# Low parts of q and k on VectorE, and the routing maximum between two operand sets of GpSimd

### What is the reference?

```python
B, H, S, D = 4, 8, 576, 64          # attention, window 128
scores = q @ k.T / sqrt(D);  scores = where(mask, scores + bias, -1e9)
attn = softmax(scores);  x = (attn @ v) as [N=2304, 512]

logits = x @ w_gate                  # N x 8
logits = logits - logits.max()       # the maximum over all tokens and experts
P = exp(logits)
for _ in range(8):
    P /= P.sum(1, keepdims=True) + 1e-09
    P /= P.sum(0, keepdims=True) + 1e-09
    P *= N / E
out = sum_e P[:, e] * (relu(x @ w1[e]) @ w2[e])   # 8 experts, hidden 1024

h = out @ w_in;  y = (h * cos(h)) @ w_out         # hidden 2048
```

### Which lines change?

GpSimd's `split_pair` (both high and both low parts of q and k of one block) becomes `round_pair`, which makes the high parts only; the low parts are subtracted on VectorE, at its stage g = 0 of the block before. With the time that this frees on GpSimd, operands (0,5) and (0,6) move a block earlier and (1,0), (1,1), (1,2) into the attention loop. The maximum over partitions stands after set 1 and ahead of set 2. SyncE's order of stores and loads follows. On VectorE the preparation at the start is put in another order.

```diff
@@ -189,8 +189,8 @@
 
         v_in = [sem("v_in0"), sem("v_in1")]
         k_in, q_in = [sem("k_in0"), sem("k_in1")], [sem("q_in0"), sem("q_in1")]
-        k_high, k_low, q_high, qk_split = sem("k_high"), sem("k_low"), sem("q_high"), sem("qk_split")
-        q_high0, q_split0 = sem("q_high0"), sem("q_split0")
+        k_high, q_high, qk_split = sem("k_high"), sem("q_high"), sem("qk_split")
+        q_high0 = sem("q_high0")
         const_step, bias_ok = sem("const_step"), sem("bias_ok")
         consts, v_ones, mix_clear = sem("consts"), sem("v_ones"), sem("mix_clear")
         scored, biased, exped = sem("scored"), sem("biased"), sem("exped")
@@ -242,7 +242,8 @@
             return sum(slot[4] for slot in pt_slots(g))
 
 
-        PIECES = {10: ((0, 0), (0, 1)), 11: ((0, 2),), 12: ((0, 3),), 13: ((0, 4),), 14: ((0, 5),), 15: ((0, 6),)}
+        PIECES = {10: ((0, 0), (0, 1)), 11: ((0, 2),), 12: ((0, 3),), 13: ((0, 4), (0, 5)), 14: ((0, 6), (1, 0), (1, 1)),
+                  15: ((1, 2),)}
 
         block = ctx.enter_context(nc.Block())
 
@@ -319,11 +320,13 @@
             sp.wait_ge(qk_split, BLOCKS)
             for i in (P1, P2, P6, P3, P5):
                 load_slot(0, 0, i, built=0)
-            store_operand(1, 0)
+            store_operand(1, 3)
             sp.wait_ge(biased, ALL)
             load_slot(0, 0, P7, built=0)
             load_slot(0, 0, P4, built=0)
-            for q in range(1, PRODUCTS):
+            for i in (P1, P2, P5):
+                load_slot(1, 1, i, built=1)
+            for q in range(4, PRODUCTS):
                 store_operand(1, q)
                 load_slot(1, 1, BUILD[q - 1], built=1)
             load_slot(1, 1, P4, built=1)
@@ -476,64 +479,52 @@
                 nc.gpsimd.tensor_tensor(staged[:, g % 2, 1, :, :], src, staged[:, g % 2, 0, :, :].bitcast(F32),
                                         ALU.subtract).then_inc(op_ok, 1)
 
-            def split_pair(m):
-
+            def round_pair(m):
 
                 buf = m % 2
                 if m >= 2:
                     pool.wait_ge(scored, 3 * (m - 1))
                 pool.wait_ge(k_in[buf], 16 * (m // 2 + 1))
                 nc.gpsimd.tensor_copy(k_hi[:, buf, :], k_raw[:, buf, :]).then_inc(k_high, 1)
-                pool.wait_ge(k_high, m + 1)
-                nc.gpsimd.tensor_tensor(k_lo[:, buf, :], k_raw[:, buf, :], k_hi[:, buf, :].bitcast(F32),
-                                        ALU.subtract).then_inc(k_low, 1)
-                if m == 0:
-                    pool.wait_ge(k_low, 1)
-                    pool.wait_ge(q_split0, 1)
-                    pool.sem_inc(q_high, 1)
-                    pool.sem_inc(qk_split, 1)
-                    return
-                pool.wait_ge(q_in[buf], 16 * (m // 2 + 1))
-                nc.gpsimd.tensor_copy(q_hi[:, buf, :], q_raw[:, buf, :]).then_inc(q_high, 1)
-                pool.wait_ge(k_low, m + 1)
-                pool.wait_ge(q_high, m + 1)
-                nc.gpsimd.tensor_tensor(q_lo[:, buf, :], q_raw[:, buf, :], q_hi[:, buf, :].bitcast(F32),
-                                        ALU.subtract).then_inc(qk_split, 1)
-
-
-            split_pair(0)
+                if m:
+                    pool.wait_ge(q_in[buf], 16 * (m // 2 + 1))
+                    nc.gpsimd.tensor_copy(q_hi[:, buf, :], q_raw[:, buf, :]).then_inc(q_high, 1)
+
+
+            round_pair(0)
             nc.gpsimd.memset(vv[:, :, :, :, D:DV], 1.0).then_inc(v_ones, 1)
             nc.gpsimd.memset(wg_pad[:, :, :], 0.0).then_inc(const_step, 1)
             pool.wait_ge(wg_in, 16)
             pool.wait_ge(const_step, 5)
             nc.gpsimd.tensor_copy(wg_pad[:, :, 0:E], wg_raw[:, :, :]).then_inc(wg_ok, 1)
-            split_pair(1)
+            round_pair(1)
             w1_sums(0)
-            split_pair(2)
+            round_pair(2)
             for i in (P1, P2, P6):
                 w1_slot(0, i)
-            split_pair(3)
+            round_pair(3)
             for i in (P3, P5, P7):
                 w1_slot(0, i)
-            split_pair(4)
+            round_pair(4)
             w1_slot(0, P4)
-            split_pair(5)
-            split_pair(6)
+            round_pair(5)
+            round_pair(6)
             for c in (0, 1):
                 w2_chunk(0, c)
-            split_pair(7)
+            round_pair(7)
             for c in (2, 3):
                 w2_chunk(0, c)
             for m in range(8, BLOCKS):
-                split_pair(m)
+                round_pair(m)
                 for n, q in PIECES.get(m, ()):
                     make_operand(n, q)
-            for n in range(1, PAIR_TILES):
-                for q in range(PRODUCTS):
-                    make_operand(n, q)
+            for q in range(3, PRODUCTS):
+                make_operand(1, q)
 
             pool.wait_ge(sk_pmax, 1)
             nc.gpsimd.partition_all_reduce(sk_max[:, 1:2], sk_max[:, 0:1], PART, REDUCE_MAX).then_inc(sk_gmax, 1)
+            for q in range(PRODUCTS):
+                make_operand(2, q)
 
             with pool.Fori(1, MOE_UNITS) as v:
                 w1_sums(v)
@@ -1049,6 +1040,8 @@
                     turn_out(n - 1)
                 if g == 1 and m >= 1:
                     norm(m - 1)
+                if g == 0 and m + 1 < BLOCKS:
+                    split_pair(m + 1)
                 if n + 3 < ALL:
                     add_bias(n + 3)
 
@@ -1059,14 +1052,26 @@
                                                           in1=outside[:, :], op0=ALU.mult, op1=ALU.add)
                 return last
 
-            make_bias(0, 2)
+            def split_pair(m):
+
+                buf = m % 2
+                if m >= 2:
+                    dve.wait_ge(scored, 3 * (m - 1))
+                if m:
+                    dve.wait_ge(q_high, m)
+                else:
+                    dve.wait_ge(q_high0, 1)
+                nc.vector.tensor_tensor(q_lo[:, buf, :], q_raw[:, buf, :], q_hi[:, buf, :].bitcast(F32), ALU.subtract)
+                dve.wait_ge(k_high, m + 1)
+                nc.vector.tensor_tensor(k_lo[:, buf, :], k_raw[:, buf, :], k_hi[:, buf, :].bitcast(F32),
+                                        ALU.subtract).then_inc(qk_split, 1)
+
+            make_bias(0, 1)
             dve.wait_ge(q_in[0], 16)
             nc.vector.tensor_copy(q_hi[:, 0, :], q_raw[:, 0, :]).then_inc(q_high0, 1)
-            make_bias(2, 4)
-            dve.wait_ge(q_high0, 1)
-            nc.vector.tensor_tensor(q_lo[:, 0, :], q_raw[:, 0, :], q_hi[:, 0, :].bitcast(F32),
-                                    ALU.subtract).then_inc(q_split0, 1)
-            make_bias(4, H).then_inc(bias_ok, 1)
+            make_bias(1, 2)
+            split_pair(0)
+            make_bias(2, H).then_inc(bias_ok, 1)
             dve.wait_ge(bias_ok, 1)
             for n in range(-3, ALL):
                 stage(n)
```

### What does the profiler show before the change?

How to read it: one execution, slowest core, us unless ns; L and a number is a source line. 1 busy time by engine, 2 the same in 40 slices (tenths; PEclk the granted TensorE clock), 3 DMA queues, 4 the chain that set the end, 5 groups by cost and what they waited for, 6 DMA issues and landing times.

```text
span 2075.2 us, 32822 instructions
## 1 busy us (share of the span) xinstructions
PE 2045.3 (99%) x10950; PEld 1840.3 (89%) x10950; DVE 982.6 (47%) x2032; ACT 686.8 (33%) x1537; POOL 741.9 (36%) x705
## 2 busy tenths in 40 slices
PE   8999899999999999999999999999999999999999
PEld 7888788899899899899899899899899898998998
DVE  4554254454343443443443443344344347756666
ACT  4654122222222222222222122122122244655655
POOL 8584541322223031422223032322313498424210
PEclk9999999999999999999999999999999999999999
DMA  3457663644553554554554463554454668735544
GB/s 113 114 176 284 255 272 136 241 193 179 221 226 149 216 227 154 231 212 178 202 232 160 199 250 147 214 230 180 181 232 183 237 269 321 266 153 222 215 167 153
DMA packets 99146, 424.97 MB, mean 205 GB/s; under 512 B 28432, under 2 KB 28432, under 8 KB 93968
## 3 DMA queue, kind: packets, MB, share of 16 engines
q1 hardware_dynamic: 99088, 424.20, 53.5%
HBM read 386.42 MB, written 37.75 MB: 204 GB/s over the span
## 4 chain that ended last, share of the span: by engine, by line
PE 95%; DVE 2%; issue 1%; POOL 1%; DMA 1%; ACT 0%; DVEq 0%; SPq 0%; ACTq 0%; POOLq 0%
PE bank L673 32%; PE bank L690 30%; PE mix_bank L690 15%; PE mix_bank L673 9%; PE mix_bank L616 3%; PE bank L597 2%; PE bank L577 2%; DMA operands<-staged 1%; DVE h_lo L1234 0%; PE bank L629 0%; PE bank L707 0%; POOL staged L476 0%; DVE h_turn L1220 0%; POOL x_sum L467 0%; PE bank L746 0%
## 5 line engine op out<-in xcount | busy, mean ns | idle before, releaser
L673 PE MATMUL bank<-ring,w 128*128 128x384 f32 x3960 | 724.6, 336 | 9.5 <-DVE y L1161 7.5
L673 PEld LDWEIGHTS bank<-ring,w 128*128 128x128 f32 x3960 | 692.8, 188 | 17.0 <-issue 8.6
L690 PE MATMUL bank<-w,h_hi 128*128 128x512 f32 x1920 | 594.3, 391 | 0.0
L864 ACT ACTIVATE h_turn<-bank 128x384 f32<-128x384 f32 x360 | 176.5, 490 | 1010.9 <-PE bank L673 1009.4
L690 PEld LDWEIGHTS bank<-w,h_hi 128*128 128x128 f32 x1920 | 360.3, 188 | 72.7 <-DVE h_lo L1234 0.6
L690 PE MATMUL bank<-w,h_lo 128*128 128x512 f32 x960 | 375.6, 391 | 0.0
L690 PE MATMUL mix_bank<-w,h_hi 128*128 128x512 f32 x960 | 297.3, 391 | 2.3 <-DVE h_lo L1234 2.3
L427 POOL CAST w<-raw 128x512 fp32r<-128x512 f32 x80 | 51.9, 649 | 606.5 <-PE bank L673 606.5
L1140 DVE SCALAR_TENSOR_TENSOR h_lo<-bank,h_hi 128x384 fp32r<-128x384 f32 x288 | 159.6, 554 | 157.7 <-ACT h_hi L869 153.2
L673 PE MATMUL mix_bank<-ring,w 128*128 128x384 f32 x1080 | 216.7, 335 | 0.0
L690 PEld LDWEIGHTS mix_bank<-w,h_hi 128*128 128x128 f32 x960 | 179.3, 188 | 40.4 <-DVE h_lo L1234 4.0
(11 more groups left out here) (121 smaller groups left out, 1907.6 us busy)
## 6 DMA issues: line engine op xcount, KB each, us to landing
ring<-operands SPq DMA_DIRECT2D x420, 768.0 KB, 8.1
operands<-staged SPq DMA_DIRECT2D x42, 768.0 KB, 5.2
raw<-in_wA SPq DMA_DIRECT2D x20, 1024.0 KB, 10.5
raw<-in_wB SPq DMA_DIRECT2D x20, 1024.0 KB, 6.6
k_raw<-in_kT SPq DMA_DIRECT2D x16, 288.0 KB, 3.4
q_raw<-in_qT SPq DMA_DIRECT2D x16, 288.0 KB, 4.7
out<-y SPq DMA_DIRECT2D x18, 256.0 KB, 2.2
vv<-in_v SPq DMA_DIRECT2D x32, 128.0 KB, 2.4
```

Source lines behind the costliest of these rows:

```text
L673: last = nc.tensor.matmul(bank[4 * f + PRODUCT_BANK[i]][:, 0:TOK], w1[:, i, w, c, fs], ring[:, i, x, c, :], start=(c == 0 and s == 0 and i ...
L690: last = nc.tensor.matmul(bank[Y_BANK[SUB * j + n]][:, :], h[:, j, f, ns], w2[:, w, f, :], start=(f == order[0] and s == 0), stop=(f == or ...
L864: nc.scalar.activation(h_turn[:, j, f, :], bank[src][:, 0:TOK], ACT.Copy, scale=scale).then_inc(kept, 1)
```

### How fast was the old version?

| | before |
|---|---|
| median of 3 runs | 2072.43 us (2064.24 to 2073.99) |
| the profiled execution's own time | 2077.02 us |
| its span in the profile | 2075.2 us |
| PE busy | 2045.3 us, 99% of the span |
| DVE busy | 982.6 us, 47% |
| ACT busy | 686.8 us, 33% |
| POOL busy | 741.9 us, 36% |
| granted TensorE clock, 225 to 250 us | 0.98 |
| granted TensorE clock, 250 to 275 us | 0.81 |
| granted TensorE clock, all other stretches to 600 us | 1.00 |
| a store of an operand (operands<-staged), 768 KB | 5.2 us from issue to landing |
| a load into the ring (ring<-operands), 768 KB | 8.1 us |
| POOL k_lo / q_lo (L488 / L500), 128x576 | 1.43 / 1.41 us |

### Did it help?

The edit cost 1.5% of the run time.

The changed kernel takes 2100.93 us (median of 4 runs, 2097.24 to 2110.35), before 2071.68 us (4 runs): ratio 1.0154, 95% interval 1.0111 to 1.0198. It is 29 us slower, where 4 us was forecast. The profiled execution has a span of 2095.5 us, 20.3 us more than before. The other 9 us of the 29 are not in the two profiles: the changed kernel's profiled execution took 2097.24 us, 4 us less than its median, and that of the kernel before took 2077.02 us, 5 us more than its median.

A forecast was written before the change was run, and what follows sets the result against it. TensorE was taken to bound the kernel, at 99% of the span. Attention's small terms and a net +3 us behind attention were summed to +4 us: 2076 us, range 2063 to 2086.

The forecast's parts named there:

- 0 to 2 us for the subtractions: Attention, 15 blocks: normalization ends some 0.5 us later, TensorE's 0.36 us idle swallows most; 0 to 2 us lost.
- 2 to 3 us for block 14: Attention, block 14: three operands precede block 15's rounding, the third waits for a store; 2 to 3 us of TensorE waiting.
- 0.5 us won at the start: Start of attention: the first scores start about 0.5 us earlier.
- 3 us behind attention: First expert periods, 246 to 272 us: TensorE waits for the ring instead of the maximum, clock still falls; net +3 us.
- Two subtractions of about 0.7 us per block on VectorE, 1.4 us: Attention: q and k subtractions leave GpSimd, 1.4 us each there, for VectorE; 1.4 us per block of 9.8 us.
- They delay only the normalization: Attention: the pair stands ahead of VectorE's normalization, before which VectorE idled only 0.87 us; it ends some 0.5 us later.
- Operands ahead of the rounding for block 15: Attention, block 14: the third of three operands waits for a store landing 5.2 us after issue; 2 to 3 us.
- The clock was counted only behind attention: First expert periods: TensorE still waits, for the ring, and its clock still falls; within the net +3 us there.
- The maximum holds GpSimd for 17 us also ahead of set 2: Behind attention: 17 us between sets 1 and 2; last operand ready near 250 us instead of 247; net +3 us.
- the strongest rival: Behind attention: 10.8 us belong to GpSimd's loop; last operand near 240 us, kernel 2063 us; faster by over 0.5% given 0.13.

### Why was the prediction wrong?

The forecast was 2076 us, 4 us slower, with the loss behind attention. The kernel became 29 us slower (ratio 1.0154), and in the profiled execution attention itself ended 22 us later, at 198.3 instead of 176.3 us.

**Main cause: the two subtractions were put on VectorE straight ahead of the bias addition that frees the score banks for the next block's first scores, and that addition had only 1.2 us to spare.** Before the change it was done at 108.78 us in one block and its scores started at 110.02 us; the pair takes 1.4 us where it runs alone. In the changed kernel the scores wait 16.0 us for that bias over attention; before, only a weight load waited for it, 0.4 us. With the low parts moved alone, and nothing else, the kernel took 2085.8 us (ratio 1.008) and attention ended 13.7 us later. With the very same subtractions on VectorE, but two stages (a third of a block) earlier, it took 2073.0 us and attention ended 2.5 us later; and with the whole change and its pair moved like that (and one operand moved behind a rounding), attention ended where it had ended before, 176.6 us, and the kernel took 2077.2 us; some 2 us of that are luck at the start, where the first pair didn't happen to meet GpSimd. The earlier stage is no place without a waiting bias addition, it is one with room: there the bias had been done 3.7 us before its scores.

The same scores also read the low parts. Behind the bias addition instead of ahead of it, in the same stage, the pair would by the times above have been ready at about 110.2 us, 0.2 us late (an estimate); no run tried that.

Point by point:

- *The sum: 4 us.* The terms as they were written, 0 to 2 us for the subtractions, 2 to 3 us for block 14, 0.5 us won at the start and 3 us behind attention, add up to about 6 us at their middles and not to 4.
- *Two subtractions of about 0.7 us per block on VectorE, 1.4 us.* Right where they run alone: 0.75 us each.
- *They delay only the normalization, by 0.5 us, and TensorE's idle time swallows most of it; 0 to 2 us in all.* This is the step that failed. The pair does not stand only ahead of the normalization, it stands first ahead of the bias addition of the same stage, and the first scores of the next block wait for that one, since they write the banks that it reads. I followed the wrong consumer. Undisturbed, a block went from 9.85 to 10.21 us, 0.36 us each or 5 us in 14 blocks. The rest of the 13.7 us that the low parts alone cost attention lies at the start (2.9 us) and in the few blocks where the pair met GpSimd (6 us).
- *The price of one subtraction carried over from a place where GpSimd was idle.* I took 0.74 us from one instruction at the start. Beside a GpSimd instruction, the pair took 3.6 us instead of 1.4: q_lo started 0.14 us behind a GpSimd subtraction of 1.81 us, lasted 2.28 us and ended 0.61 us behind its end. The Trainium skill, "SBUF — State Buffer", in "SBUF: two separate sides", states that a VectorE instruction with two SBUF inputs and a GpSimd instruction that reads SBUF share a pair of ports as an exclusive lock, and whichever starts first keeps it for the whole instruction; the trace agrees, in both directions (GpSimd's cast of 0.66 us took 1.26 us behind k_lo). The bias additions, whose first input is in PSUM, kept their 0.42 us. But this alone isn't the cause: with the pair at the earlier stage k_lo was still held up (1.83 us), and TensorE did not notice.
- *Operands ahead of the rounding for block 15 cost 2 to 3 us.* The mechanism was right, the size too small. With the moved operands, stores and maximum alone, the scores of block 15 waited 4.2 us for their split into high and low parts on GpSimd, attention ended 5.4 us later and the kernel took 2081.3 us (ratio 1.0044). The third operand waited 3.4 us for a store, and the split for block 15, 4.3 us, stood whole behind it. I priced the wait and left out TensorE's clock: it was at 0.51 of full speed from 160 to 165 us.
- *The clock was counted only behind attention.* The sum had no term for it in attention, where it stood at 1.00 before. In the changed kernel the clock stood at 0.54 from 180 to 185 us; with one operand moved behind the rounding, the waits were 4.5 us shorter, but the clock stood at 0.50 from 155 to 170 us and the time stayed 2101 us.
- *The maximum holds GpSimd for 17 us also ahead of set 2, and net the last operand comes 3 us later.* Right in kind: GpSimd was held 14 us. The Trainium skill, "GPSIMD Engine Reference", in "Instruction dispatch", gives about 6 us for the first call of freshly loaded code on GpSimd; the trace has a gap of about that size, 5.7 us, ahead of the maximum, and another of 8.1 us before the second instruction behind it. Measured from the first expert product, the last operand came at 70.9 us instead of 70.7, so the net was zero and not 3 us; TensorE waited 7.0 us for the ring where it had waited 7.5 us for the maximum. With the maximum put back behind set 2 that wait fell to 2 us and the stretch became 4.9 us shorter. Most of the 10.8 us behind the maximum belongs to it and not to the loop that followed there, since 8.1 us stayed where no loop follows; so the faster outcome that I had named as the strongest rival did not come.

What stays open: the kernel with both moves has before's attention and before's span in the profile (2074.2 against 2075.2 us), yet its timed runs are 0.18 to 0.46% above before's. And how much of the 29 us is lower clock rather than waits is known only roughly. In the profile 16 us of the 22 are waits of the scores; the clock was 0.97 on average up to 200 us instead of 1.00, which is 6 us (an estimate: 0.03 of 200 us). The changed kernel's other three executions had a lower mean clock than the profiled one, 0.987 to 0.991 instead of 0.995, and took 1 to 13 us longer, so in them more of the loss is clock. It goes with the waits: with the pair two stages earlier the mean clock was 0.997 to 1.000 in all ten executions.

### What carries over to other kernels?

Before an instruction is put on an engine that is half idle, look at what stands behind it in that engine's order and who waits for each of those, above all for the instruction that frees a buffer. VectorE's busy share of 56% in attention before the change said nothing of slack; the time from the end of that instruction to the start of the one that needs it did, 1.2 us at one stage and 3.7 us at another. Here the same 1.4 us of work per block cost the kernel 16 us at the first and 2 to 5 us at the second. A long one-off on an engine, as the maximum that held GpSimd for 14 us, belongs where the least stands behind it: behind the last operands instead of ahead of them, the stretch after attention was 4.9 us shorter.

### What did the runs show of the hardware?

- A VectorE subtraction with both inputs in SBUF and a GpSimd cast or subtraction took turns: the one that started later ended about its own work after the end of the other, 0.6 us for the VectorE subtraction and 0.5 to 0.7 us for a GpSimd cast: 0.75 us became 2.28 us, 0.66 us became 1.26 us. The bias additions of VectorE, which read one input from PSUM, kept their 0.42 us beside a GpSimd subtraction (at 178.25 us).
- TensorE's clock took very different courses behind nearly the same wait. In the changed kernel the scores waited 1.9 us at 152.9 us and the clock stood at 0.77 from 155 to 160 us and higher in the stretch behind; with one operand moved they waited 1.9 us at 151.8 us and it stood at 0.50, its lower level of 1.2 GHz, from 155 to 170 us. With the maximum put back, which leaves attention's instructions as they are, they waited 2.3 us at 174.8 us and it stood at 0.50 from 175 to 190 us, where the changed kernel, after 3.4 us at 179.2 us, stood at 0.54 from 180 to 185 us and at 1.00 behind. The difference in waits alone doesn't tell the difference in time.
- The `partition_all_reduce` of one column held GpSimd 14 us ahead of set 2: 5.7 us before it, 0.4 us, and 8.1 us before the second instruction behind it. The first instruction behind it, a cast of 0.9 us, ran at once.
